# A chunk's logarithm between Square and Abs of the next chunk, on ScalarE

## The diff under test

In the second stage's loop, the Abs of the new chunk moves behind the logarithm of the old chunk; the table load at the second chunk, which stays directly in front of the logarithm, thereby comes before Abs too. The exponential of the old chunk stays last. The split of the next block's input (`input_high`), issued once in the second half at the first chunk, stays behind that chunk's Abs. The order on ScalarE for a chunk was Identity, Square, Abs (new), Ln, Exp (old); it becomes Identity, Square (new), Ln (old), Abs (new), Exp (old). Nothing else changes.

```diff
                             nc.scalar.activation(quad[:, jj % W_SLOTS, :], h, ACT.Square, scale=root[:, 5:6])
-                            nc.scalar.activation(lin[:, jj % A_SLOTS, :], h, ACT.Abs,
-                                                 scale=absb[:, 0:1]).then_inc(hid2_read, 1)
-                        if half == 1 and cc == 0 and has1(n + 1):
-                            input_high(n + 1)
                         if has2(n - 1) and cc == 1:
                             nc.scalar.preload_act_table_set("natural_log_exp_and_others")
                         if old:
                             jo = (jj - 1) % A_SLOTS
                             act.wait_ge(q_ready, j)
                             nc.scalar.activation(lin[:, jo, :], quad[:, (jj - 1) % W_SLOTS, :], ACT.Ln,
                                                  bias=biases[:, 0:1], scale=LN_SCALE).then_inc(ln_done, 1)
+                        if new:
+                            nc.scalar.activation(lin[:, jj % A_SLOTS, :], h, ACT.Abs,
+                                                 scale=absb[:, 0:1]).then_inc(hid2_read, 1)
+                        if half == 1 and cc == 0 and has1(n + 1):
+                            input_high(n + 1)
+                        if old:
                             act.wait_ge(ln_done, j)
```

## The program it belongs to

```python
def _moe2_ref(x, w_in, w_out, a, b):
    h = x @ w_in                      # 8192x192 @ 192x2048
    h2 = h * h
    h3 = h2 * h
    P = a[0] + a[1] * h + a[2] * h2 + a[3] * h3
    Q = 1.0 + np.abs(b[0]) * np.abs(h) + np.abs(b[1]) * h2
    g = P / (Q + 1e-06)
    return g @ w_out                  # 2048x192

# x -> _attn_ref (taps of 7, 8 heads) -> _moe_ref (g = h - tanh(h)) -> _moe2_ref
```

## Baseline

| | before |
|---|---|
| time, median of 3 | 1457.45 us (1456.05 to 1457.82) |
| profiled execution | 1456.5 us, span 1454.7 us, mean granted clock 0.992 |
| PE busy | 1295.5 us (89%) |
| ACT busy | 1256.0 us (86%) |
| DVE busy | 1163.6 us (80%) |
| POOL busy | 982.7 us (68%) |
| chain that ended last | DVE 45%; PE 23%; issue 16%; ACT 11%; POOL 2%; DMA 1% |

### Profiler output for the unedited kernel

How to read it: one execution, slowest core, us unless ns; L and a number is a source line. 1 busy time by engine, 2 the same in 40 slices (tenths; PEclk the granted TensorE clock), 3 DMA queues, 4 the chain that set the end, 5 groups by cost and what they waited for, 6 DMA issues and landing times.

```text
span 1454.7 us, 20302 instructions
## 1 busy us (share of the span) xinstructions
PE 1295.5 (89%) x6016; PEld 1065.2 (73%) x6016; DVE 1163.6 (80%) x1752; ACT 1256.0 (86%) x1974; POOL 982.7 (68%) x716
## 2 busy tenths in 40 slices
PE   1789999999999999999999999999999999999876
PEld 1568777777877777777777877777787777777754
DVE  7757888778888777888777788777788877788877
ACT  3568999989899898989989899998989989898877
POOL 5487686767768676676867768776776867654422
PEclk9899999999999999999999999999999999999999
DMA  7300010000000000000000001000000000000000
GB/s 190 103 1 31 1 34 9 11 30 11 30 0 11 30 11 30 11 30 0 11 30 11 30 0 41 0 11 30 11 30 0 11 30 11 1 12 1 1 11 12
DMA packets 12256, 31.57 MB, mean 22 GB/s; under 512 B 1220, under 2 KB 7490, under 8 KB 11712
## 3 DMA queue, kind: packets, MB, share of 16 engines
q1 hardware_dynamic: 11936, 31.19, 6.9%
q10 hardware_dynamic: 288, 0.00, 0.0%
HBM read 24.89 MB, written 6.29 MB: 21 GB/s over the span
## 4 chain that ended last, share of the span: by engine, by line
DVE 45%; PE 23%; issue 16%; ACT 11%; POOL 2%; DMA 1%; DVEq 0%; ACTq 0%; SPq 0%; POOLq 0%
DVE work L579 10%; DVE work L581 9%; DVE hid L530 9%; DVE work L527 8%; PE acc L407 7%; PE hid L387 3%; DVE work L534 3%; PE hid L388 3%; PE hid L391 3%; PE hid L389 3%; PE hid L390 3%; DVE in_tail L559 2%; DVE g L547 2%; ACT L353 2%; POOL g_lo L258 2%
## 5 line engine op out<-in xcount | busy, mean ns | idle before, releaser
L265 POOL TENSOR_TENSOR work<-work 128x512 f32<-128x512 f32 x256 | 331.3, 1294 | 232.3 <-ACT work L348 228.3
L258 POOL TENSOR_TENSOR g_lo<-g,g_hi 128x512 fp32r<-128x512 f32 x256 | 335.5, 1322 | 217.7 <-ACT g_hi L315 217.2
L407 PE MATMUL acc<-down,work 128*128 128x192 f32 x2048 | 380.6, 329 | 40.9 <-DVE work L534 40.9
L407 PEld LDWEIGHTS acc<-down,work 128*128 128x128 f32 x2048 | 343.9, 190 | 78.3 <-DVE work L534 43.4
L387 PE MATMUL hid<-in_hi,up_hi 128*128 128x512 f32 x512 | 247.8, 484 | 90.0 <-DVE work L581 54.4
L547 DVE TENSOR_TENSOR g<-hid,g 128x512 f32<-128x512 f32 x256 | 170.5, 685 | 108.1 <-ACT g L309 107.7
L579 DVE TENSOR_TENSOR work<-work,hid 128x512 f32<-128x512 f32 x256 | 174.5, 682 | 100.5 <-ACT work L348 100.1
L309 ACT ACTIVATE g<-hid 128x512 f32<-128x512 f32 x256 | 150.1, 598 | 84.8 <-PE hid L391 53.1
L344 ACT ACTIVATE work<-hid,neg 128x512 f32<-128x512 f32 x256 | 196.6, 768 | 13.9 <-PE hid L391 12.0
L389 PE MATMUL hid<-in_hi,up_lo 128*128 128x512 f32 x512 | 204.7, 400 | 0.0
L388 PE MATMUL hid<-in_lo,up_hi 128*128 128x512 f32 x512 | 204.5, 399 | 0.0
(11 more groups left out here) (76 smaller groups left out, 1990.5 us busy)
## 6 DMA issues: line engine op xcount, KB each, us to landing
x_rows<-in_x SPq DMA_DIRECT2D x14, 960.0 KB
out<-res SPq DMA_DIRECT2D x16, 384.0 KB, 2.3
work<-in_moe_w_in SPq DMA_DIRECT2D x2, 1024.0 KB, 11.9
work<-in_moe_w_in SPq DMA_DIRECT2D x4, 512.0 KB, 13.0
taps<-in_weight_gen SPq DMA_DIRECT2D x16, 112.0 KB, 2.0
work<-in_moe_w_out SPq DMA_DIRECT2D x1, 1536.0 KB, 19.6
down<-in_moe_w_out SPq DMA_DIRECT2D x1, 1536.0 KB, 9.4
x_rows<-in_x SPq DMA_DIRECT2D x1, 768.0 KB
```

The lines of the kernel that those rows point to most:

```text
L258: nc.gpsimd.tensor_tensor(g1_lo[:, cc, :], g1[:, cc % G_SLOTS, :], g1_hi[:, cc, :].bitcast(F32), ALU.subtract).then_inc(lo1_ready, 1)
L265: nc.gpsimd.tensor_tensor(quad[:, jj % W_SLOTS, :], quad[:, jj % W_SLOTS, :], lin[:, jj % A_SLOTS, :], ALU.add).then_inc(q_ready, 1)
L407: mm = nc.tensor.matmul(acc2[:, t // 2, t % 2 * D:(t % 2 + 1) * D], acts[:, t * P:(t + 1) * P], down2[:, c, :], start=(c == 0 and t % 2 == ...
```

## Timing with the edit

Change in run time: +3.6%.

| | before | after |
|---|---|---|
| time, median | 1457.57 us (1456.05 to 1457.82, 4 runs) | 1509.41 us (1507.78 to 1514.18, 4 runs) |
| ratio | | 1.0363, 95% interval 1.0338 to 1.0389 |
| profiled execution | 1456.5 us, span 1454.7 us | 1507.78 us, span 1506.0 us |

The kernel is 3.6% slower. Two lines were added, so that L579 of before is L581 after, L581 is L583, L527, L530 and L534 are L529, L532 and L536, and L547 is L549; Ln is now L353, Abs L356, Exp L371 and the table load L349.

The account below looks back on a forecast made before the run. The prediction took VectorE to set the pace where the change acts; 16 x 0.65 + 16 x 1.95 = 41.6 us, less about 2.6 us, gave 1496.5 us. It predicted 1497 us, range 1480 to 1509.

Parts of the forecast that it names:

- the sign: Whole kernel: predicted slower with chance 0.90, the same 0.05, faster 0.05.
- the mechanism: Second stage: Abs, which releases L579, GpSimd's sum and TensorE, waits behind the previous chunk's logarithm; this hurts at the second chunk.
- what sets the pace: Second stage of a half block: five back-to-back VectorE operations, 3.45 us a chunk, set the pace.
- the second chunk: Abs behind table load and logarithm starts L579 1.95 us later; 0.65 us shows in first halves, 1.95 us in second.
- The sum: Second-chunk delays over 16 blocks: 41.6 us, less about 2.6 us for the last two blocks, which normalize no taps.
- in steady chunks that is harmless: ScalarE runs ahead of VectorE: Steady chunks of the second stage: Abs waiting behind the previous chunk's logarithm was claimed to cost nothing.
- the way to no loss: End of each half: ScalarE hands over earlier, TensorE's slack absorbs delays, about 1455 us; chances 0.05 the same, 0.05 faster.

## Review

### Why the sign and the mechanism were right, and a term was missing

The measured cause: Abs releases other engines (VectorE's numerator, L579 of before, and GpSimd's sum), and the change put work in front of it. A half is eight chunks of the second layer's activation, and the program has 32 halves. Over all of them this cost 36.5 us at the second chunk, where the work is a table load and a logarithm, and 16.3 us at the end of the half, where the next stage waits for the last logarithm. With Abs put back at the last chunk alone the kernel took 1496.48 us instead of 1509.41 us, and with Abs put back at the second and third chunks as well, 1460.46 us, against 1455.63 us for the kernel before.

**Right: what sets the pace.** The forecast said that VectorE's five operations a chunk, 3.45 us, set the pace of the stage. From the first to the sixth Newton step of a half (VectorE's refinement of the quotient) the changed kernel takes 551.0 us over all halves, as before. ScalarE's 19 us of saved busy time bought nothing.

**Right: the second chunk.** The forecast put VectorE's start 0.65 us later in the first half of a block, where 1.29 us of idle time takes up part, and 1.95 us later in the second half, where there is none. Measured: 0.64 and 1.98 us. Moving the table load alone ahead of Abs gave +0.03 and +1.36 us by the same slack, 1475.67 us in all against 1455.98 us. The sum was forecast at 39 us and is 36.5 us: the taps are not normalized in the last three blocks, where the forecast took off two, so 13 halves and not 14 show the full 1.98 us; and the first half of the program came out 0.84 us shorter instead of longer, a stretch that lies anywhere between 4.93 and 7.00 us in the seven traces.

**Wrong: "in steady chunks that is harmless: ScalarE runs ahead of VectorE".** This is the step that failed; it was applied to all chunks behind the second and put the end of the half at nothing. The lead was real but small: in the kernel before, Abs ended 0.25 us ahead of VectorE's use at the third chunk, 0.51 us at the fourth and 0.76 us at the fifth, and the move takes about 0.6 us. The lead is enough from the fifth chunk on, but the last chunk has no next chunk to fill the time between Abs and its own logarithm. Before, Ln and Exp of the seventh chunk stood there while GpSimd added (1.29 us); after, only an Exp of 0.70 us does, and ScalarE waits 0.82 us. The last logarithm came 25.67 us after the half's first L579 instead of 24.23 us, 1.44 us later where VectorE was only 0.64 us later. (Of the 1.44 us, 0.84 us stood in front of that chunk already, as TensorE delivered it later after the late second chunk.) The delay went through the table load and tanh to VectorE's last Newton step and to TensorE, and came to 16.3 us, or 0.53 us a half. With the last chunk's Abs put back alone, 14.1 of these 16.3 us went; with the second chunk's alone put back, 5 us of them, as TensorE was less late. Without this term the forecast fell 12 us short, just past the end of its range.

**Wrong in sign: the way to no loss.** The forecast's counter-case was that ScalarE would hand over earlier at the end of a half. It hands over later, since its last logarithm waits for a sum that begins at the moved Abs.

**Not foreseen, and hidden by the change itself.** With Abs put back at the second and last chunks the kernel still took 1469.09 us, as VectorE then waits 0.30 us for Abs at the third chunk. In the full change this cost is zero, since VectorE is already late by more. So the parts don't simply add: 30 us come back with the second chunk alone put back (1479.32 us), while its own stretch is worth 36.5 us.

**What GpSimd's 29% of the chain meant.** The chain that ended last names GpSimd for 29% of the changed kernel and for 2% once the last chunk's Abs is put back, for 13 us. The chain enters GpSimd at the one wait per half that is real (0.82 us) and then follows GpSimd's own program back through the half, although GpSimd was idle for 291.7 us in front of these sums. Its share is no price.

### What to carry to other kernels

When two instructions of an engine are swapped to fill a stall, look at which semaphores they raise: an instruction that releases other engines shouldn't move behind one that only this engine needs, least of all behind a table load. Price such a move separately at the first chunks, in the steady part, and at the last chunk; slack in the steady part says nothing of the two ends, where a queue of work is being filled or drained. A large share in the chain of waits is a pointer to the one wait through which the chain came, and undoing that wait alone tells its price.

### What the runs showed of the hardware

The stall between the logarithm and the exponential that reads it was smaller than its removal might suggest: the exponential starts 0.76 us after the logarithm when it follows directly (729.69 to 730.45 us before), and an independent Abs starts 0.61 to 0.63 us after it (734.66 to 735.27 us after); a chunk on ScalarE went from 3.19 us (Identity at 713.47 and 716.66 us) to between 3.03 and 3.13 us, until ScalarE had to wait for TensorE's 3.64 us a chunk. The Trainium skill, page "ScalarE: Activation LUTs", section "What ACT_TABLE_LOAD costs", says that activations in a row overlap by about 93 ns. This trace agrees for the independent pair: Ln lasts 0.72 us and Abs starts 0.61 us behind its start, an overlap of 0.11 us. The dependent pair loses that overlap and 0.04 us more.
